# A Gram of 64 by 64 tokens in one matmul a head, its blocks reordered by ScalarE's copies

### What does this kernel compute?

```python
k_n = k / (np.linalg.norm(k, axis=-1, keepdims=True) + 1e-06)
state = np.zeros((B, H, D, D), dtype=np.float32)
for t in range(S):
    kt, vt, bt = (k_n[:, :, t], v[:, :, t], beta[:, :, t, None])
    y[:, :, t] = np.einsum('bhd,bhde->bhe', q[:, :, t], state)
    v_old = np.einsum('bhde,bhd->bhe', state, kt)
    state = state + bt[:, :, :, None] * np.einsum('bhd,bhe->bhde', kt, vt - v_old)
```

### What was edited?

Each head's Gram is one matmul of 64 by 64 tokens, where it was two matmuls of 32 rows. Its columns stand in the order of the tokens, so the second block of rows no longer has its own block first. The copy by ScalarE, one of 128 partitions a bank, becomes four of 32 partitions: the first block of rows as it is, the second with its two blocks of columns swapped.

```diff
+            def own_first(g, j):
+                act.wait_ge(made, after("kw", g, j))
+                dst = gram[g % 2][:, 8 * j:8 * j + 8]
+                src = bank_of("kw", g, j)[:].rearrange("q (p x t) -> q p x t", x=2, t=BLK)
+                for h in range(2):
+                    first, second = (slice(h * HALF + x * BLK, h * HALF + (x + 1) * BLK) for x in range(2))
+                    act.copy(dst[first].rearrange("q p (x t) -> q p x t", x=2), src[first])
+                    ins = act.copy(dst[second].rearrange("q p (x t) -> q p x t", x=2), src[second][:, :, ::-1])
+                ins.then_inc(copied, 1)
...
-                    wide("kw", g + 2, 0, gram[par])
-                    wide("kw", g + 2, 1, gram[par])
+                    own_first(g + 2, 0)
+                    own_first(g + 2, 1)
...
-                    for x in range(2):
-                        for b in range(QUADS):
-                            for h in range(2):
-                                both = k_turned[par][feats(b), turned_key(b, c, i, h)].rearrange("q (x t) -> q x t", x=2)
-                                first = h * HALF + x * BLK
-                                mm = pe.matmul(out[b][first:first + BLK, i * CHUNK:(i + 1) * CHUNK], both[:, x],
-                                               both[:, ::-1] if x else both, start=True, stop=True)
-                            if i == QP - 1 and x:
-                                mm.then_inc(made, 1)
+                    for b in range(QUADS):
+                        for h in range(2):
+                            tokens = k_turned[par][feats(b), turned_key(b, c, i, h)]
+                            mm = pe.matmul(out[b][HEADS[h], i * CHUNK:(i + 1) * CHUNK], tokens, tokens, start=True, stop=True)
+                        if i == QP - 1:
+                            mm.then_inc(made, 1)
```

More of the change, by code:

```diff
@@ L457, in body @@
                     take(g, 11)
-                    wide("kw", g + 2, 2, gram[par])
-                    wide("kw", g + 2, 3, gram[par])
+                    own_first(g + 2, 2)
+                    own_first(g + 2, 3)
                 take(g, 12)
@@ L481, in _ @@
             for j in range(WIDE):
-                wide("kw", 0, j, gram[0])
+                own_first(0, j)
             lengths(0)
@@ L488, in _ @@
             for j in range(WIDE):
-                wide("kw", 1, j, gram[1])
+                own_first(1, j)
             for j in range(WIDE):
```

### What did one profiled run look like?

One profiled execution on the slowest core, in us unless ns is written; L12 is line 12 of the kernel. 1 busy time (PEld: TensorE's weight loads), 2 busy tenths in 40 slices (PEclk: granted clock), 3 DMA queues, 4 the chain that ended last, 5 costly groups with the idle time before them and its releaser, 6 DMA issues.

```text
span 2206.3 us, 41705 instructions
## 1 busy us (share of the span) xinstructions
PE 2139.1 (97%) x16682; PEld 1772.6 (80%) x16682; DVE 672.1 (30%) x1240; ACT 511.8 (23%) x945; POOL 391.8 (18%) x346
## 2 busy tenths in 40 slices
PE   7888969999999999999999999999999999999998
PEld 5666768888888888888888888888888888888887
DVE  7887755212222222222221222222222222211111
ACT  4444441112112111211221121112112112322211
POOL 0000020002102210410220140123014011522221
PEclk8998979999999999999999999999999999999999
DMA  7333210002000100200010020001002001000001
GB/s 165 60 73 72 59 41 29 26 5 67 10 5 30 46 8 6 67 10 5 21 55 5 10 67 5 10 11 60 9 10 64 8 10 33 29 15 15 14 16 27
DMA packets 118745, 70.23 MB, mean 32 GB/s; under 512 B 81408, under 2 KB 111104, under 8 KB 118656
## 3 DMA queue, kind: packets, MB, share of 16 engines
q1 hardware_dynamic: 115600, 63.57, 11.1%
q10 hardware_dynamic: 3056, 5.34, 0.7%
HBM read 62.50 MB, written 6.39 MB: 31 GB/s over the span
## 4 chain that ended last, share of the span: by engine, by line
PE 84%; DVE 0%; issue 0%; ACT 0%; DVEq 0%; ACTq 0%
PE mbank L1259 35%; PE mbank L1273 35%; PE mbank L1421 9%; PE mbank L1436 5%; DVE x_lo L1237 0%; DVE h_lo L1142 0%; DVE stage L1399 0%; ACT x_lo L1130 0%; ACT weights L1090 0%; DVE scaled L1159 0%; DVE sums L1194 0%; DVEq L1158 0%; ACT h_hi L1085 0%; ACTq L1084 0%
## 5 line engine op out<-in xcount | busy, mean ns | idle before, releaser
L1259 PE MATMUL mbank<-x_hi,weights 128*128 x2304 | 710.6, 390 | 2.1 <-DVEq L1195 1.4
L1273 PE MATMUL mbank<-h_hi,weights 128*128 128x512 f32 x2304 | 709.2, 389 | 0.0
L1142 DVE SCALAR_TENSOR_TENSOR h_lo<-mbank,h_hi 128x512 fp32r<-128x512 f32 x384 | 265.5, 692 | 954.8 <-ACT h_hi L1085 954.5
L1085 ACT ACTIVATE h_hi<-mbank 128x512 fp32r<-128x512 f32 x384 | 229.7, 598 | 1246.3 <-PE mbank L1259 1246.3
L1259 PEld LDWEIGHTS mbank<-x_hi,weights 128*128 128x128 f32 x2304 | 433.0, 188 | 92.8 <-issue 1.5
L1273 PEld LDWEIGHTS mbank<-h_hi,weights 128*128 128x128 f32 x2304 | 432.4, 188 | 89.7
L1259 PE MATMUL mbank<-x_lo,weights 128*128 x1152 | 448.8, 390 | 0.0
L1273 PE MATMUL mbank<-h_lo,weights 128*128 128x512 f32 x1152 | 448.1, 389 | 0.0
L1049 POOL TENSOR_TENSOR acc<-acc,scaled 128x512 f32 (+1 forms) x126 | 159.3, 1293 | 1009.2 <-DVE scaled L1159 1009.2
L1259 PEld LDWEIGHTS mbank<-x_lo,weights 128*128 128x128 f32 x1152 | 216.7, 188 | 44.9
L1273 PEld LDWEIGHTS mbank<-h_lo,weights 128*128 128x128 f32 x1152 | 216.2, 188 | 45.0
(11 more groups left out here) (129 smaller groups left out, 1177.0 us busy)
## 6 DMA issues: line engine op xcount, KB each, us to landing
stage<-in_moe_w_dram SPq DMA_DIRECT2D x64, 192.0 KB, 3.7
p_wide<-p_rows SPq DMA_DIRECT2D x48, 256.0 KB, 3.2
stage<-in_moe_w_dram SPq DMA_DIRECT2D x168, 64.0 KB
k_rows<-in_k_dram SPq DMA_DIRECT2D x48, 96.0 KB, 3.3
q_rows<-in_q_dram SPq DMA_DIRECT2D x48, 96.0 KB
v_raw<-in_v_dram SPq DMA_DIRECT2D x24, 192.0 KB, 4.5
out_dram<-stage SPq DMA_DIRECT2D x48, 96.0 KB, 2.1
v_sb<-in_moe_w_dram ACTq DMA_DIRECT2D x7, 512.0 KB
```

Of the source, the lines that this page charges most:

```text
L1085: act.activation(h_hi[:, f % RING], banks[f % 2][:], ACT.Relu).then_inc(high_h, 1)
L1142: dve.scalar_tensor_tensor(h_lo[:, f % RING], banks[f % 2][:], 0.0, h_hi[:, f % RING].bitcast(F32), ALU.max, ALU.subtract).then_inc(low_h, 1)
L1259: mm = pe.matmul(banks[f % 2][:], w[:, k, f], x[:, tile], start=first, stop=(k == K - 1 and x is x_lo))
L1273: mm = pe.matmul(banks[2 + K * s + k][:], w[:, f, cols], h[:, f % RING], start=(f == 0 and w is w2_hi and h is h_hi), stop=(f == FC - 1 an ...
```

### How fast was the old version?

| what | value |
|---|---|
| time, median of 3 runs | 2213.58 us (2210.88 to 2215.35) |
| the profiled execution's own time | 2208.04 us |
| its span | 2206.3 us |
| TensorE matmul busy, whole span | 2139.1 us (97%) |
| VectorE busy | 672.1 us (30%) |
| ScalarE busy | 511.8 us (23%) |
| 0 to 50.6 us: TensorE, VectorE, ScalarE busy | 34.59, 35.53, 19.62 us |
| 100.6 to 155 us: the same | 47.68, 40.14, 29.86 us |
| 206 to 256 us: the same | 45.33, 38.89, 19.83 us |

### Faster or slower?

Change in run time: +0.79%.

The kernel became slower: 2231.73 us median (2227.59 to 2233.43, 4 runs) against 2212.51 us (2210.88 to 2215.35, 4 runs). The ratio is 1.0079 with a 95% interval of 1.0065 to 1.0093, so 14 to 21 us were lost.

The account below looks back on a forecast made before the run. In an attention stage of about 330 us TensorE and ScalarE take turns over banks. Start 4.3 plus bodies 6 less stalls 2.5 gave 7.8 us slower: 2221 us, range 2211 to 2229.

Parts of the forecast that it names:

- The length of a copy of 32 partitions: Gram copies on ScalarE: 32 partitions take as long as 128, 2.3 us a bank, 42 us more work over six groups.
- The start: Before the first compose: the first inverse waits for all Gram copies, sixteen pieces ending at 21.7 instead of 17.44, 4.3 us later.
- The four bodies: Loop bodies 0 to 3: products wait for the last two Gram copies, 1.5 us a body, 6 us, less 2.5 for stalls.
- The matmuls: Gram on TensorE: 768 matmuls at 18 ns take 13.9 us instead of 21.8, 8 us less, plus some issue stalls.
- The rival: ScalarE's added work fits its idle time; matmuls and half the stalls come off, about 2206 us; faster by over 0.2%: 0.12.

### Why was the prediction wrong?

**Main cause.** ScalarE copies each Gram bank in four pieces of 32 partitions, each as long as the single copy of 128 partitions (0.58 us). That is 42 us more work on ScalarE, which does its work in a fixed order and on which TensorE waits for free PSUM banks and copied operands. With the matmuls as they were and these copies alone the kernel took 2238.4 us against 2209.4 us; TensorE waited for the Gram copies and ran a larger part of its work at half clock. The new matmul alone made the kernel faster, 2195.2 us. The two parts are worth +28.5 and -13.5 us by their ratios, together +15 us; the whole change measured +17.5 us (14 to 21).

The direction was forecast rightly (slower by 7.8 us, 2221 us, range 2211 to 2229); the size was not, since the kernel took 2231.7 us. By the steps:

**The length of a copy of 32 partitions.** Forecast 2.3 us a bank from the copies of `gd`, 42 us in all; measured 55.3 us of Gram copies where there were 13.0. Right. The Trainium skill, "ScalarE: Activation LUTs", section "Step-by-step: what each stage is for", says that the engine passes one element per cycle and lane whatever the function; the trace agrees, since a copy of 384 elements took 0.48 us and one of 512 took 0.57 to 0.61 us, on 32 or on 128 partitions.

**The start.** The first inverse waits for all Gram copies; forecast 4.3 us. With the copies alone the first compose (the small matmuls that put in the block across) came 4.4 us later. In the profile of the whole change it was 5.9 us, but there the key transposes ahead of the Gram, which the change does not touch, already took 3.04 us in place of 1.94. The step was right for the copies.

**The four bodies, the step that failed.** The loop's bodies 0 to 3 were priced at 3.5 us: I compared the end of the last Gram copies with the start of the products of queries and keys in body 0, put 1.5 us on each body with the shorter Gram already in it, and took 2.5 us back for stalls. They lost 16.7 us. Three things were missing from that step.

The first is that TensorE waits for Gram copies at two places in a body. Its waits in the four bodies after the change, with their total, number and longest (L704 are the products, L682 the query transposes, L332 holds the last piece of a Gram bank's copy):

```profile
PE bank L704 <- ACT gram L332: 12.4, 4, 3.5
PE bank L682 <- ACT gram L332: 9.1, 8, 1.7
```

They are 21.5 us, or 5.4 us a body. ScalarE works 4.7 us on each pair of banks; the query transposes wait for the first pair and the products for the second. I had given the first pair about 1 us, as a delay of the read-out and the query copies, and priced only the second.

The second is the clock. TensorE after the change, in body 0 and behind the same wait in bodies 1 and 2 (the last two rows):

```profile
99.20 1.15 PE L780 MATMUL bank<-state,k_turned 48*64 48x48 f32 x64
103.31 1.98 PE L704 MATMUL bank<-q_turned,k_turned 48*64 48x64 f32 x64 [2.96 <-ACT gram L332]
105.23 1.65 PE L728 MATMUL bank<-v_out_sb,v_turned 128*128 128x384 f32 x2
...
109.36 1.16 PE L704 MATMUL bank<-q_turned,k_turned 48*64 48x64 f32 x64
...
156.71 1.98 PE L704 MATMUL bank<-q_turned,k_turned 48*64 48x64 f32 x64 [3.49 <-ACT gram L332]
...
212.11 1.99 PE L704 MATMUL bank<-q_turned,k_turned 48*64 48x64 f32 x64 [2.96 <-ACT gram L332]
```

and the windows of three stretches of body 0, with the granted clock third from the end:

```profile
99.20:100.35 1.15, 1.15 (x65) 1.02 (x64) 0.12 (x1) 1.13 (x3) 0.00 (x0) 1.00 1.47 162
...
103.31:105.29 1.98, 1.98 (x65) 1.86 (x65) 0.00 (x0) 0.00 (x0) 0.00 (x0) 0.50 0.55 87
...
109.36:110.50 1.14, 1.14 (x66) 1.07 (x65) 1.14 (x2) 0.58 (x1) 0.00 (x0) 1.00 0.84 160
```

The clock is full (2.4 GHz) before the wait of 2.96 us and half (1.2 GHz) behind it: the 64 products take 1.98 us, and the 64 of the next half, at full clock again, 1.16. Behind the same wait in the other three bodies they take 1.98, 1.99 and 1.58 us. Over four bodies the mean granted clock (weighted by length) is 0.87 after and 0.91 before; between two levels that puts, by an estimate, about 57 us of them at half clock after and 37 us before. The Gram matmuls' busy time fell by 3.0 us in them (14.7 to 11.7) and all of TensorE's rose by 4.6, so the other work took 7.6 us more. With the copies alone, where TensorE's work is unchanged, it is 16.5 us more at a mean clock of 0.84 (about 76 us at half clock). The forecast priced all of TensorE at one speed. The Trainium skill, "TensorE: Matmul & The Clock Gate", section "A second HAM failure mode: psum-queue depth-cycling", describes a kernel that cycles through PSUM banks and whose short idles make the clock swing between its two levels; the trace agrees in the swing, with 1.00, 0.50 and 1.00 in the rows above. That the waits lowered the mean clock is read from such stretches and not shown by itself: no run held the clock fixed, and the sum of idle time does not set it. With the Gram copied in single pieces and the same extra ScalarE work done behind them, TensorE was idle 33.0 us in the bodies at a mean clock of 0.89; with the four copies alone it was idle 31.4 us at 0.84.

The third is that slack was counted that a stall had made. In body 0 before, a stall of 2.23 us with no wait behind it stood within the state products, just ahead of the query products, and left the copies time:

```profile
94.11 0.50 PE L773 MATMUL bank<-state,k_turned 48*64 48x48 f32 x20 [2.23 <-issue]
```

Such stalls were 17.6 us in bodies 0 to 3 before and 4.5 us after, but waits for ScalarE took their place. So the parts do not add up there: in the profiled executions the copies alone lost 25.4 us in the bodies and the matmuls alone gained 15.4, together 10.0 us lost, and the change lost 16.7. TensorE waited 15.8 us for the Gram copies with the old matmuls and 21.5 us with the shorter ones.

**The matmuls.** Forecast 8 us less busy time for the Gram; it fell by 5.3 us (21.8 to 16.5). A run of 32 such matmuls took 0.69 us in the bodies, 21.6 ns each, where 18 ns had been taken from the products. What the forecast had too small is the stalls: 2.5 us taken back, but with the matmuls alone they fell by 8.9 us in the bodies, and that kernel was faster by 0.61% (0.44 to 0.78).

**The rival.** "The added work fits into ScalarE's idle time, about 2206 us." ScalarE was busy 23 to 26 us of 50 in a body before, so there was idle time in plenty. The kernel with two copies of 64 partitions, whose extra work is a third, did fit: 2212.8 us, 1.0016 times before. The kernel with four did not: what counts is not the sum of idle time but how late ScalarE is at the places where TensorE needs its next result.

**Holding the banks or ScalarE's order.** Freeing the banks first and doing the same extra ScalarE work afterwards still took 2233.1 us, 20 to 31 us more than before; TensorE then waited 10.6 us in the bodies for the query copies instead, and was idle as long there (33.0 us) as with the four copies (31.4 us). So the waits come of ScalarE's extra work in its order, wherever it stands. Whether freeing the banks first gives anything back stays open: the bodies of its profiled execution lost 13.9 us against 25.4, all of the difference being busy time at a higher clock, but the two kernels' times, 2233.1 and 2238.4 us, have intervals that overlap.

### What carries over to other kernels?

When one engine empties another's buffers and does its work in a fixed order, price a longer copy at every place where the other engine needs a buffer back or a result that comes later in that order, and do it in more than one round of the loop: a stall in one round can hide the wait. Handing the buffers back before the extra work took nothing off the idle time here. An operation cut into pieces by partitions multiplies its time, so a reorder that follows partitions belongs where it costs no pieces; here the two-matmul form gave it for 5.3 us of busy time plus stalls, and the copies charged 28.5 us. The Trainium skill, "TensorEngine Tiling (Array Packing)", section "PSUM Bottleneck", warns that after a fourfold speedup of TensorE by tiling the copies out of PSUM may become the limit. Here the faster matmul alone did not make them so (in four bodies TensorE's listed waits hold none for a Gram copy); the longer copies did, with 21.5 us.

### What did the runs show of the hardware?

Half as many small matmuls saved more in stalls than in busy time: 8.9 us of "issue" idle time against 5.1 us of busy time in four bodies, when each body had 128 matmuls and as many weight loads fewer. These stalls came in single pieces of up to 4.7 us in the kernel before, and what they wait for the profile does not name; no run here isolated it.

The cost of ScalarE's time is not linear: 0.6 us more a bank cost 3.5 us in the kernel (0.9 to 6.2), 1.8 us more a bank cost 28.5 us (24.7 to 32.3).

TensorE's mean clock did not follow its idle time alone: with equal matmuls, 33.0 us idle in four bodies went with a clock of 0.89 and 185.1 us busy, 31.4 us idle with 0.84 and 198.2 us busy, each in one execution.

A copy of 32 by 512 whose source reverses two blocks of 32 columns takes 0.577 us, one in plain order 0.575 us.
